# Attention and two gated layers on one core: the low parts of the weights move from VectorE to GpSimd

### Which function is being tuned?

```python
# attention, S = 576, D = 64
cum = np.cumsum(np.maximum(s, 0.0), axis=-1)
bias = -(cum[:, :, :, None] - cum[:, :, None, :])
scores = np.where(causal, -1e9, q @ k.T / 8 + np.minimum(bias, 0.0))
attn = softmax(scores)                     # denominators + 1e-9
x = (attn @ v)  ->  [2304, 512]
# layer 1
xn = x / np.sqrt(np.mean(x * x, -1) + 1e-6) * rms_g
g, val = xn @ w_gate, xn @ w_val
x = (g * sigmoid(g) * val) @ w_out
# layer 2: the same with w2_gate, w2_val, w2_out and without the norm
```

### What was edited?

The low parts of all weights (`gv` and `wo`) are subtracted by GpSimd, not by VectorE. GpSimd's loop over heads becomes a loop over units and slots, in which the low parts stand at the slots where VectorE had them, and the normalisations of probabilities, the low part of v and the sums of squares at the attention steps (1 and 7 of 8) and head ends. The semaphores and their counts stay. The changed wait in `pe_scores` has the same value as before for both of the scores' first two uses.

```diff
-                pe.wait_ge(z_done, at - 1 if at - 1 > n * USES else at - u + u % 2 - 1 + (u % 2 == 0) * 0)
+                pe.wait_ge(z_done, at - 1)
...
-        def dve_gv(dve, i):
+        def pool_gv(pool, i):
             flat = "p a t f -> p (a t f)"
-            dve.wait_ge(gv_hi_done, i + 1)
-            nc.vector.tensor_tensor(gv_sp[i % 2][:, LO, :, :, :].rearrange(flat), raw_gv[i % 2][:, :, :, :].rearrange(flat),
+            pool.wait_ge(gv_hi_done, i + 1)
+            nc.gpsimd.tensor_tensor(gv_sp[i % 2][:, LO, :, :, :].rearrange(flat), raw_gv[i % 2][:, :, :, :].rearrange(flat),
                                     gv_sp[i % 2][:, HI, :, :, :].rearrange(flat).bitcast(FP32), ALU.subtract
                                     ).then_inc(gv_lo_done, 1)
...
-        def dve_wo(dve, i):
-            dve.wait_ge(wo_hi_done, i + 1)
-            nc.vector.tensor_tensor(wo_sp[i % 2][:, LO, :], raw_wo[i % 2][:, :], wo_sp[i % 2][:, HI, :].bitcast(FP32),
+        def pool_wo(pool, i):
+            pool.wait_ge(wo_hi_done, i + 1)
+            nc.gpsimd.tensor_tensor(wo_sp[i % 2][:, LO, :], raw_wo[i % 2][:, :], wo_sp[i % 2][:, HI, :].bitcast(FP32),
                                     ALU.subtract).then_inc(wo_lo_done, 1)
...
+            pool_gv(pool, 0)
             pool_sq(pool, FIRST // 2 - 1)
-            for n in range(FIRST, HEADS):
-                if n % 2 == 0 and n % H:
-                    pool_sq(pool, n // 2 - 1)
-                if n + 1 < HEADS:
-                    pool_norm(pool, n + 1)
-                if n % 2 == 1 and n + 1 < HEADS:
-                    pool_v(pool, n // 2 + 1)
-                if n % H == H - 1:
-                    pool_sq(pool, n // 2)
+            pool_gv(pool, 1)
+            for w in range(UNITS):
+                for slot in range(SLOTS):
+                    f, i = slot // 2, w * FT
+                    if slot < SLOTS_A:
+                        if slot % 2 == 0 and 1 <= f < FT - 1:
+                            pool_gv(pool, i + f + 1)
+                        if slot == SLOTS_A - 1:
+                            pool_wo(pool, i)
+                    else:
+                        f = slot - SLOTS_A
+                        if f + 1 < FT:
+                            pool_wo(pool, i + f + 1)
+                        if slot in (29, 32) and w + 1 < UNITS:
+                            pool_gv(pool, i + FT + (slot - 29) // 3)
+                    n, j = att_at(w, slot)
+                    if n is not None and j == 1 and n % 2 == 0 and n % H:
+                        pool_sq(pool, n // 2 - 1)
+                    if n is not None and j == 7:
+                        if n + 1 < HEADS:
+                            pool_norm(pool, n + 1)
+                        if n % 2 == 1 and n + 1 < HEADS:
+                            pool_v(pool, n // 2 + 1)
+                    ended = att_ended(w, slot)
+                    if ended is not None and ended % H == H - 1:
+                        pool_sq(pool, ended // 2)
...
-            dve_gv(dve, 0)
             dve_o(dve, FIRST - 1, 1)
-            dve_gv(dve, 1)
...
                         if f + 1 < FT:
-                            dve_wo(dve, i + f + 1)
                             dve_u_lo(dve, w, f + 1)
...
                     if slot < SLOTS_A:
-                        if slot % 2 == 0 and 1 <= slot // 2 < FT - 1:
-                            dve_gv(dve, i + slot // 2 + 1)
                         if slot == SLOTS_A - 1:
-                            dve_wo(dve, i)
                             dve_u_lo(dve, w, 0)
                     else:
-                        if slot in (29, 32) and w + 1 < UNITS:
-                            dve_gv(dve, i + FT + (slot - 29) // 3)
```

### What did one profiled run look like?

One profiled execution on the slowest core, in us unless ns is written; L12 is line 12 of the kernel. 1 busy time (PEld: TensorE's weight loads), 2 busy tenths in 40 slices (PEclk: granted clock), 3 DMA queues, 4 the chain that ended last, 5 costly groups with the idle time before them and its releaser, 6 DMA issues.

```text
span 1248.0 us, 16880 instructions
## 1 busy us (share of the span) xinstructions
PE 1167.3 (94%) x6084; PEld 966.3 (77%) x6084; DVE 757.2 (61%) x1474; ACT 587.3 (47%) x1190; POOL 158.1 (13%) x214
## 2 busy tenths in 40 slices
PE   5986999999989999999979999999989999999797
PEld 4774887788868887788858887788768888879695
DVE  6886565756576566656675666565564454466564
ACT  5883354544454445444534546444533343354444
POOL 2451011202020021203110112121100000000000
PEclk9996999999999999899989999999999999999999
DMA  6232423333233415243333313321333333245553
GB/s 158 71 87 60 123 70 105 96 88 105 79 88 110 114 53 135 65 115 95 96 95 103 105 36 111 88 85 52 110 104 108 93 93 107 71 143 152 152 153 101
DMA packets 210273, 123.94 MB, mean 99 GB/s; under 512 B 65488, under 2 KB 188368, under 8 KB 210192
## 3 DMA queue, kind: packets, MB, share of 16 engines
q1 hardware_dynamic: 207600, 118.15, 34.2%
q10 hardware_dynamic: 2592, 4.72, 1.0%
HBM read 118.04 MB, written 4.79 MB: 98 GB/s over the span
## 4 chain that ended last, share of the span: by engine, by line
PE 74%; DVE 10%; ACT 7%; DMA 5%; issue 2%; SPq 1%; POOL 0%; ACTq 0%; DVEq 0%
PE psum L583 44%; PE psum L633 16%; PE psum L452 3%; PE psum L403 3%; DMA raw_wo<-in_moe_w_out 3%; DMA raw_gv<-in_moe_w_val 2%; DVE wo_sp L558 2%; PE psum L339 2%; PE psum L340 2%; PE psum L338 2%; DVE gv_sp L546 1%; DVE u_sp L617 1%; ACT gv_sp L540 1%; ACT q_t L286 1%; PE psum L342 1%
## 5 line engine op out<-in xcount | busy, mean ns | idle before, releaser
L583 PE MATMUL psum<-xs,gv_sp 128*128 128x512 f32 (+1 forms) x2880 | 636.9, 375 | 9.4 <-DVE xs L516 6.7
L583 PEld LDWEIGHTS psum<-xs,gv_sp 128*128 128x128 f32 x2880 | 493.7, 189 | 100.0 <-issue 7.8
L633 PE MATMUL psum<-wo_sp,u_sp 128*128 128x512 f32 x648 | 163.0, 406 | 24.5 <-DVE u_sp L617 23.9
L633 PE MATMUL psum<-u_sp,wo_sp 128*128 128x512 f32 (+1 forms) x720 | 165.4, 382 | 18.0 <-DVE u_sp L617 15.4
L546 DVE TENSOR_TENSOR gv_sp<-raw_gv,gv_sp 128x1024 fp32r<-128x1024 f32 x120 | 154.4, 1287 | 38.1 <-ACT gv_sp L540 37.5
L633 PEld LDWEIGHTS psum<-wo_sp,u_sp 128*128 128x128 f32 x648 | 121.8, 193 | 59.0 <-DVE wo_sp L558 22.2
L388 POOL TENSOR_SCALAR probs<-probs,rden 128x128 f32<-128x128 f32 (+4 forms) x140 | 80.3, 593 | 675.4 <-DVE rden L381 675.4
L540 ACT ACTIVATE gv_sp<-raw_gv 128x1024 fp32r<-128x1024 f32 x120 | 126.5, 1054 | 73.0 <-PE psum L583 46.2
L633 PEld LDWEIGHTS psum<-u_sp,wo_sp 128*128 128x128 f32 x720 | 125.7, 192 | 44.2 <-issue 9.7
L554 ACT ACTIVATE wo_sp<-raw_wo 128x512 fp32r<-128x512 f32 x120 | 75.5, 629 | 169.0 <-PE psum L633 135.0
L365 DVE CUSTOM_DVE_ANT_0 probs<-psum,cum_bc 128x128 f32<-128x128 f32 (+4 forms) x140 | 67.1, 482 | 142.7 <-PE psum L342 122.3
(11 more groups left out here) (81 smaller groups left out, 1012.1 us busy)
## 6 DMA issues: line engine op xcount, KB each, us to landing
raw_gv<-in_moe_w_gate SPq DMA_DIRECT2D x120, 256.0 KB, 3.1
raw_gv<-in_moe_w_val SPq DMA_DIRECT2D x120, 256.0 KB, 3.5
raw_wo<-in_moe_w_out SPq DMA_DIRECT2D x120, 256.0 KB, 2.8
cum_bc<-cum_scratch SPq DMA_DIRECT2D x32, 288.0 KB, 4.2
out<-u_all ACTq DMA_DIRECT2D x18, 256.0 KB, 2.0
q_raw<-in_q SPq DMA_DIRECT2D x32, 128.0 KB, 2.5
k_raw<-in_k SPq DMA_DIRECT2D x32, 128.0 KB, 2.4
v_raw<-in_v SPq DMA_DIRECT2D x32, 128.0 KB, 2.4
```

The lines of the kernel that those rows point to most:

```text
L583: mm = nc.tensor.matmul(psum[:, bank, 0:n], gv_sp[i % 2][:, ww, a, c, :], xs[:, xx, c, 0:n], start=c == 0 and j == 0, stop=c == KT - 1 and ...
L633: mm = nc.tensor.matmul(o, lhs, rhs, start=f == 0 and j == 0, stop=f == FT - 1 and j == 2)
```

### How long did it take before?

| what | us |
|---|---|
| median of three runs | 1249.43 |
| the profiled execution's own time | 1249.88 |
| its span in the trace | 1248.0 |
| TensorE busy | 1167.3 (94%) |
| VectorE busy | 757.2 (61%) |
| ScalarE busy | 587.3 (47%) |
| GpSimd busy | 158.1 (13%) |
| VectorE, low parts of gate and value weights (L546), 120 | 154.4 |
| VectorE, low parts of w_out (L558), 120 | 93.1 |
| GpSimd, all normalisations of probabilities (L388), 160 | 91.4 |
| TensorE idle from 1128 us to the end | 18.7 |

### What happened to the run time?

Change in run time: +3.2%.

The changed kernel takes 1288.51 us (median of four runs, 1287.43 to 1291.84) against 1249.72 us before: a ratio of 1.032, 95% interval 1.029 to 1.036, so 39 us slower. The forecast was 1262 us.

A forecast was written before the change was run, and what follows sets the result against it. TensorE was taken to bound most of the run, and a loop over two raw buffers to be as long as its work in the last block's gate phases and bound its down phases alone. 1249 + 18 (tail) - 5 (before it) = 1262 us, range 1250 to 1277.

The forecast's parts named there:

- The loop of the last block: Last block: transfer, high part and low part over two raw buffers set the pace; GpSimd's low parts make the tail 18 us longer.
- forecast 12.6: Tail's gate loop: grows by 1.26 us over two buffers, 0.63 us a pair, 12.6 us for some 20 pairs.
- forecast 5.5: Tail's down loop: grows by 0.55 us over two buffers, 5.5 us for some 20 tiles.
- GpSimd's durations: GpSimd's low parts: 2.44 ns a column, so 2.5 us for 1,024 columns and 1.25 us for 512.
- The faster rate: Not-slower case: GpSimd near 2.0 ns a column, tail costs only 11 us; chances 0.16 within 0.5%, 0.08 faster.
- that case: Not-slower case: besides the faster rate, most of the 27.4 us of waits before the tail vanish, ending at about 1243 us.
- I count a net 5 us back: Before the tail: of TensorE's 27.4 us of waits for the low part of u, a net 5 us is won.
- the slot freed on VectorE: Before the tail: w_out's low part, stretched to 2.98 us beside GpSimd's work, leaves VectorE's queue.

### Why was the prediction wrong?

**The main cause.** The change costs 39 us in two halves. One is the tail (the last two units), 19.4 us in the profile, where GpSimd's slower low part (2.39 against 1.24 us, 1.30 against 0.70) lies in the loop that sets the pace. The other is before the tail, 18 us. There VectorE's remaining subtraction of two SBUF operands, the low part of u (the operand of the down product), is held while GpSimd's reading instructions run: its busy time went from 83 to 171 us, and one instance of 0.69 us lasted 7.82 us. With that one instruction given a single SBUF operand and all else kept, the changed kernel took 1250.8 us in place of 1288.5.

**The loop of the last block: right.** The forecast was that transfer, high part and low part over two raw buffers set the pace there, and that the low part's extra time counts half for each tile. It said 18 us; 19.4 were measured, and with the last block's low parts back on VectorE the tail took 129.0 us again. The gate phases grew by 11.4 us (forecast 12.6). The down phases grew by 8.0 us (forecast 5.5). The forecast left out two things there that it had named elsewhere: gate tiles of 2.52 us stand between w_out tiles in GpSimd's queue and lie on the chain, and the low part of u is held. Without the one (only w_out's low parts moved) these two phases grew by 5.0 us, without the other (one SBUF operand) by 5.6 us. In the first of the two the granted clock was 0.90, against 1.00 before.

**GpSimd's durations: right.** 2.44 ns a column, from one subtraction of v, gave 2.5 and 1.25 us; the means were 2.42 and 1.36 us. The faster rate by which the kernel might have been no slower did not come, nor did most of TensorE's waits for the low part of u vanish, as that case wanted: 27.4 us became 37.3.

**"I count a net 5 us back" before the tail: the step that failed.** It measured 18 us lost, an error of 23 us of the 26 by which the forecast missed. The sign was reasoned from a row that showed the mechanism: VectorE's low part of w_out at 2.98 us beside GpSimd's v instruction. The forecast took the slot freed on VectorE as the gain, and mentioned, without a price, that the low part of u reads two SBUF operands too and would meet a GpSimd three times as busy (3.8 times by its own figures: 158 us and 450 more; 604 were measured). The price was to be had from the same place in the trace of the kernel before:

```profile
353.31 1.14 POOL L476 TENSOR_TENSOR sq<-x_t 128x576 f32<-128x576 f32 x1
354.53 1.73 POOL L478 TENSOR_TENSOR sq_sum<-sq_sum,sq 128x576 f32<-128x576 f32 x1
354.92 1.88 DVE L617 TENSOR_TENSOR u_sp<-u_all,u_sp 128x512 fp32r<-128x512 f32 x1
```

The low part of w_out of 2.98 us began at 352.01 us and ended at 355.00, past the v instruction and 0.55 us after the square behind it; the low part of u right after it took 1.88 us and ended 0.55 us after the sum of squares in the second row. So a held instruction loses what is left of the other's run. In a down phase of the changed kernel the low part of u typically becomes ready about 0.5 us after GpSimd has begun its 1.3 us of w_out, so it loses about 0.7 us: its median went from 684 to 1360 ns. Where GpSimd had several instructions ready in a row it lost all of them, 6.2 us of TensorE's time at one place in each of three blocks, against 2.7 before; after these TensorE's granted clock was at half for the first 4 to 6 us. Of the 19 us that the down phases grew by, about 13 are TensorE's waiting and about 6 its products at the lower clock.

**What the offload was worth without the hold.** Where TensorE bound the gate phases, nothing: 659.1 and 659.8 us. In the down phases it was worth 17 us (334.5 us with the one-operand instruction, 351.4 before). But that gain is itself relief from the hold: GpSimd's v instruction and squares already held VectorE in the kernel before, and moving v's split one head earlier won 18.6 us (1229.0 us) with no offload at all.

**Is it the reading of SBUF, or being busy?** The reading. In the kernel before, 621 us of extra subtractions on GpSimd that nobody waited for cost 79 us; 471 us of zeros written by GpSimd at the same places left VectorE's subtraction at 690 ns, and the kernel was faster than before. On VectorE's side it is the second SBUF operand. In the changed kernel, instructions with one of two operands in PSUM kept their times (a mean of 683 ns for 512 columns before, 684 after), though 65 of the 96 in the group shown now overlapped GpSimd's reading instructions. So did a reciprocal with its one operand in SBUF (3352 and 3353 ns), though GpSimd ran for 2.8 us of three of the four:

```profile
L597 DVE SCALAR_TENSOR_TENSOR u_all<-u_all,psum 128x512 f32<-128x512 f32 x96 | 65.7, 684 | 115.2 <-ACT u_all L592 115.2
...
L501 DVE RECIPROCAL rinv<-rinv 128x512 f32<-128x512 f32 x4 | 13.4, 3353 | 12.0 <-ACT rinv L495 12.0
```

One kind with a single SBUF operand was held all the same: the cast of the normalised x, with a median of 426 ns, lasted 1402 ns in the two of 16 instances of 512 columns that overlapped a GpSimd subtraction. SBUF — State Buffer, a page of the Trainium skill, says this in its section "Who interferes with whom": a VectorE instruction with two SBUF inputs and a GpSimd instruction that reads SBUF exclude each other for a whole instruction, and a VectorE instruction in a two-port mode and any GpSimd instruction do so too. The trace agrees for the two inputs (1360 against 684 ns), and the wait went on past one instruction (7.82 us through five); which mode the cast ran in no trace shows. The forecast had no loss from such waits to set against the slot freed on VectorE.

**The zeros, and what stays open.** The instruction with one operand wrote zeros, so the low part of u left in TensorE's products was all zero; that this by itself moves no time was not tested apart. The traces speak against it: TensorE's products in the down phases were busy for 316.1 us with the zeros, and for 316.1 us in the kernel with v's split moved earlier, where all values were as usual. Its down phases (334.5 us) agree with those of the run with GpSimd's zeros (334.9 us), again with usual values. Why the cast is held and the reciprocal is not was not tested.

### What carries over to other kernels?

Before moving an elementwise instruction from VectorE to GpSimd, list what stays on VectorE and reads two SBUF operands: as here, each of those can be held for the rest of GpSimd's current instruction, and for a whole run of them if GpSimd has several ready, so look first whether VectorE's other work has an operand in PSUM or has slack. A row whose duration is several times that of its kind is a price list for the change, and the busy engine beside it in the timeline names the cause. Where a loop of transfer, conversion and use over two buffers is as long as the consumer's work, any slower stage in it is paid in full per loop; more buffers take the transfer out of it (the tail fell from 128.6 to 116.9 us).

### What did the runs show of the hardware?

- VectorE's subtraction waited through five GpSimd instructions that followed one another without a pause (7.82 us; 7.82 and 7.81 us at two more places): it got no turn between them, only when GpSimd paused, if for 0.08 us, and ended 0.55 us after the last. Behind four in a row, in the run with extra subtractions, it took 5.09 us.
- The hold works both ways: GpSimd's subtraction of 512 columns averaged 1726 ns in the run where VectorE made all low parts beside it, 1300 ns where VectorE's low part of u read one SBUF operand and GpSimd made all low parts of the weights.
- GpSimd instructions that only write (memset of 1,056 columns, 982 ns) held nothing: 690 ns for VectorE's subtraction. More work on GpSimd made that kernel 15 us faster, because it parted two reading instructions in GpSimd's queue.
